# Attention and two feed-forward layers on one core: values products one slot later, the first two iterations in a new order with 3 KB moves, and another form of the last curve

**Profile.** How to read it: one execution, slowest core, us unless ns; L and a number is a source line. 1 busy time by engine, 2 the same in 40 slices (tenths; PEclk the granted TensorE clock), 3 DMA queues, 4 the chain that set the end, 5 groups by cost and what they waited for, 6 DMA issues and landing times.

```text
span 1357.0 us, 20348 instructions
## 1 busy us (share of the span) xinstructions
PE 1322.8 (97%) x5792; PEld 1063.7 (78%) x5792; DVE 1047.4 (77%) x1616; ACT 936.0 (69%) x1695; POOL 776.8 (57%) x556
## 2 busy tenths in 40 slices
PE   5999999999999999999999999999999999999997
PEld 4777888888888888788887888888888888877784
DVE  6568878778778787787787877877878778777677
ACT  2666767667677676676776766767767667666655
POOL 2616466475574665755746657557466575565546
PEclk9999999999999999999999999999999999999999
DMA  9010220211202202112022021020220210201000
GB/s 358 16 37 18 63 55 8 62 27 35 62 0 62 54 8 62 31 31 62 3 59 54 8 62 35 27 62 6 56 54 8 62 39 23 55 19 37 8 1 16
DMA packets 82744, 59.11 MB, mean 44 GB/s; under 512 B 6688, under 2 KB 74400, under 8 KB 82080
## 3 DMA queue, kind: packets, MB, share of 16 engines
q1 hardware_dynamic: 82720, 58.81, 16.2%
HBM read 17.89 MB, written 6.29 MB: 18 GB/s over the span
## 4 chain that ended last, share of the span: by engine, by line
issue 43%; POOL 31%; PE 17%; DVE 4%; ACT 1%; SPq 1%; POOLq 1%; DMA 1%; ACTq 0%; DVEq 0%
POOL g_lo L320 22%; POOL pT_lo L315 8%; PE hidden L595 2%; PE hidden L597 2%; PE hidden L596 2%; PE sums L595 2%; PE sums L597 2%; PE sums L596 2%; POOL q_lo L288 2%; DVE stages L533 1%; PE attn L595 1%; DVE stages L539 1%; PE attn L597 1%; PE attn L596 1%; SPq L261 1%
## 5 line engine op out<-in xcount | busy, mean ns | idle before, releaser
L320 POOL TENSOR_TENSOR g_lo<-stages,g_hi 128x512 fp32r<-128x512 f32 x384 | 530.9, 1383 | 521.8 <-ACT g_hi L388 520.1
L549 DVE SCALAR_TENSOR_TENSOR g_lo<-hidden,g_hi 128x512 fp32r<-128x512 f32 x384 | 262.4, 683 | 213.0 <-ACT g_hi L401 212.9
L401 ACT ACTIVATE g_hi<-hidden 128x512 fp32r<-128x512 f32 x384 | 229.7, 598 | 254.6 <-PE hidden L597 247.9
L533 DVE SCALAR_TENSOR_TENSOR stages<-stages 128x512 f32<-128x512 f32 x384 | 302.5, 788 | 20.5 <-ACT stages L410 18.7
L410 ACT ACTIVATE stages<-hidden 128x512 f32<-128x512 f32 x384 | 230.7, 601 | 69.7 <-PE hidden L597 44.1
L539 DVE TENSOR_TENSOR stages<-hidden,stages 128x512 f32<-128x512 f32 x384 | 265.5, 691 | 13.2
L388 ACT ACTIVATE g_hi<-stages 128x512 fp32r<-128x512 f32 x384 | 242.3, 631 | 36.7 <-DVE stages L539 36.5
L315 POOL TENSOR_TENSOR pT_lo<-stages,pT_hi 128x512 fp32r<-128x512 f32 x132 | 198.4, 1503 | 0.0
L595 PE MATMUL sums<-g_hi,w2o_lo 128*128 128x512 f32 x384 | 152.9, 398 | 4.3 <-POOL g_lo L320 2.8
L595 PE MATMUL hidden<-x_hi,w1i_lo 128*128 128x512 f32 x384 | 152.5, 397 | 4.1 <-DVE g_lo L549 2.6
L595 PE MATMUL hidden<-x_hi,w2i_lo 128*128 128x512 f32 x384 | 152.4, 397 | 0.7 <-DVE x_lo L586 0.6
(11 more groups left out here) (110 smaller groups left out, 2020.0 us busy)
## 6 DMA issues: line engine op xcount, KB each, us to landing
stages<-stages SPq DMA_DIRECT2D x352, 96.0 KB, 2.2
q_raw<-qT SPq DMA_DIRECT2D x24, 256.0 KB, 2.7
stages<-kvT SPq DMA_DIRECT2D x12, 512.0 KB, 8.7
outT<-stages SPq DMA_DIRECT2D x24, 256.0 KB, 2.0
stages<-w_out SPq DMA_DIRECT2D x2, 1024.0 KB, 14.0
stages<-w_in SPq DMA_DIRECT2D x2, 1024.0 KB, 14.0
stages<-w_inT SPq DMA_DIRECT2D x1, 1024.0 KB, 13.9
probs<-w_sr SPq DMA_DIRECT2D x1, 64.0 KB, 1.9
```

The lines of the kernel that those rows point to most:

```text
L320: nc.gpsimd.tensor_tensor(g2_lo[s % RING][:], g2[s % RING], g2_hi[s % RING][:].bitcast(F32), ALU.subtract).then_inc(g2_split, 1)
L401: nc.scalar.activation(g1_hi[s % RING][:], h1[s % HBANKS], ACT.Relu).then_inc(g1_hi_done, 1)
L533: nc.vector.scalar_tensor_tensor(g2[s % RING], g2[s % RING], 1.0, g2[s % RING], ALU.min, ALU.mult).then_inc(bent_done, 1)
L549: nc.vector.scalar_tensor_tensor(g1_lo[s % RING][:], h1[s % HBANKS], 0.0, g1_hi[s % RING][:].bitcast(F32), ALU.max, ALU.subtract).then_inc ...
```

**Starting point.**

- median of 3 runs: 1360.33 us (1360.24 to 1360.64)
- the profiled execution: 1358.82 us
- its span, first to last instruction: 1357.0 us
- mean granted TensorE clock: 0.997
- busy in the span: TensorE, VectorE, ScalarE, GpSimd: 97%, 77%, 69%, 57%

**Task.**

```python
k = v = kv_flat                                  # 768 x 128
s = scale * (q @ k.T); s -= s.max(-1)
a = exp(s); a /= a.sum(-1) + 1e-09
x = a @ v                                        # 12288 x 128
h = x @ w1_in;  x = maximum(0.01 * h, h) @ w1_out            # 2048 hidden columns
h = x @ w2_in                                                # 2048 hidden columns
g = where(h >= 1, h, where(h <= -1, 0, (h + 1) ** 2 / 4))
out = g @ w2_out
```

**Modification.** It has five parts.

1. `VALUE_SLOT` moves the values products from slots 9 to 14 to slots 10 to 15. The last one, in slot 15, stands in front of `mlp2_in(15)` instead of behind it.
2. The squares lie in another order in `squares` and `moved`: each of the 16 moves takes from each of 32 partitions one run of 768 numbers (3 KB) instead of six runs of 128 numbers (512 bytes). `pT_raw[k]` becomes four runs of 128 with a step of 768, read by ScalarE and GpSimd; the transposes write with another step.
3. Iteration 0: the normalisation of block 1 goes from ScalarE to VectorE, each tile right behind its inversion; TensorE's transposes of block 1 stand at the end of slots 7 to 9, and the values products of slot s+1 directly behind `mlp1_in`; the fourth score tile of block 2 and what follows it move to iteration 1.
4. Iteration 1: the scores of block 3 start two slots later (slots 2, 4, 6, 8), its square transposes four slots later (7, 9, 11, 13), and the queries of block 3 are split in slots 0 and 1, not at the end of iteration 0.
5. Iterations 22 and 23 do two of the late products in front of `mlp2_in(0)` instead of one (`early`). Iteration 24 forms the curve as clamp(h, -1, 1) on VectorE from PSUM, `Square(0.5 c + 0.5)` on ScalarE, and the maximum with h on VectorE.

```diff
-VALUE_SLOT = {9 + k: k for k in range(KC)}
+VALUE_SLOT = {10 + k: k for k in range(KC)}
-NEXT_SCORE = {9 + 2 * t: t for t in range(SUB)}
+NEXT_SCORE = {9 + 2 * t: t for t in range(SUB - 1)}
+SECOND_SCORE_LAG, SECOND_BLOCK_LAG = 2, 4
...
-        squares_by_tile = squares.rearrange("p (b t r) -> p b t r", t=SUB, r=SQ)
-        squares_by_quad = squares.rearrange("p (k q c) -> p k q c", q=QUADS, c=P)
-        moved_by_quad = moved.rearrange("p (k q c) -> p k q c", q=QUADS, c=P)
-        pT_raw = [moved[:, k * TB:(k + 1) * TB] for k in range(KC)]
+        squares_by_tile = squares.rearrange("p (q k t r) -> p t k q r", q=QUADS, t=SUB, r=SQ)
+        pT_raw = [moved.rearrange("p (q k c) -> p k q c", q=QUADS, c=P)[:, k] for k in range(KC)]
...
-                        sp.dma_start(moved_by_quad[j * SQ:(j + 1) * SQ, :, i, :],
-                                     squares_by_quad[i * SQ:(i + 1) * SQ, :, j, :]).then_inc(pT_moved, 16)
+                        sp.dma_start(moved[j * SQ:(j + 1) * SQ, i * KEYS:(i + 1) * KEYS],
+                                     squares[i * SQ:(i + 1) * SQ, j * KEYS:(j + 1) * KEYS]).then_inc(pT_moved, 16)
...
+                        if not do.mlp1:
+                            act.wait_ge(clamped, s + 1)
+                            nc.scalar.activation(g2[s % RING], g2[s % RING], ACT.Square, bias=0.5,
+                                                 scale=0.5).then_inc(squared, 1)
...
+                        if do.second and s == 1:
+                            exponentials(2, SUB - 1)
+                            split_queries(3)
+                        if do.second and s == 2:
+                            normalise(2, SUB - 1)
...
+                def clamp(s):
+                    n = (j - 1) * FC + s
+                    dve.wait_ge(h2_ready, n + 1)
+                    dve.wait_ge(g2_split, n - RING + 1)
+                    nc.vector.tensor_scalar(g2[s % RING], h2_banks(do)[s % len(h2_banks(do))], -1.0, 1.0,
+                                            ALU.max, ALU.min).then_inc(clamped, 1)
...
                         if s in FIRST_EXP:
                             guard_sum(1, FIRST_EXP[s])
                             invert_sum(1, FIRST_EXP[s])
+                            normalise(1, FIRST_EXP[s])
...
+                    elif do.second and s == 0:
+                        transpose_squares(2, SUB - 2)
+                        row_max(2, SUB - 1)
...
-                        bend(s)
-                        above(s)
+                        if do.mlp1:
+                            bend(s)
+                            above(s)
+                        else:
+                            clamp(s)
+                            if s > 0:
+                                above(s - 1)
...
-                lag2, early = (LAG2, 1) if do.mlp1 else (LAG2 + 1, 2)
+                lag2 = LAG2 if do.mlp1 else LAG2 + 1
+                early = 1 if do.attend else 2
...
+                    if do.values and not do.first and s == FC - 1:
+                        values(j + 1, VALUE_SLOT[s], None)
...
+                    elif do.second and s == 0:
+                        score(2, SUB - 1)
...
-                    if do.values and not do.first and s in VALUE_SLOT:
+                    if do.values and not do.first and s < FC - 1 and s in VALUE_SLOT:
                         values(j + 1, VALUE_SLOT[s], j + 3 if do.attend else NB)
```

More of the change, by code:

```diff
@@ L67, with slots @@
 FIRST_EXP = {1: 0, 2: 1, 4: 2, 5: 3}
-FIRST_NORMALISE = {2: 0, 3: 1, 5: 2, 6: 3}
 FIRST_TRANSPOSE = {7 + i: (2 * i, 2 * i + 1) for i in range(KC // 2)}
 FIRST_VALUE = {8 + i: (2 * i, 2 * i + 1) for i in range(KC // 2)}
-NEXT_SCORE = {9 + 2 * t: t for t in range(SUB)}
-NEXT_EXP = {10: 0, 12: 1, 14: 2, 15: 3}
-NEXT_NORMALISE = {11: 0, 13: 1, 15: 2}
-NEXT_BLOCK = {12: 0, 14: 1}
+NEXT_SCORE = {9 + 2 * t: t for t in range(SUB - 1)}
+NEXT_EXP = {10 + 2 * t: t for t in range(SUB - 1)}
+NEXT_NORMALISE = {11 + 2 * t: t for t in range(SUB - 1)}
+NEXT_BLOCK = {12 + 2 * t: t for t in range(SUB - 2)}
 NEXT_Q_SLOT = 6
-Parts = namedtuple("Parts", "mlp1 mlp2 mlp2_end values attend split_q first")
+SECOND_SCORE_LAG, SECOND_BLOCK_LAG = 2, 4
+Parts = namedtuple("Parts", "mlp1 mlp2 mlp2_end values attend split_q first second")
 def parts(j):
-    return Parts(j < NB, 1 <= j <= NB, 2 <= j <= NB + 1, j + 1 < NB, j + 2 < NB, j + 3 < NB, j == 0)
+    return Parts(j < NB, 1 <= j <= NB, 2 <= j <= NB + 1, j + 1 < NB, j + 2 < NB, j + 3 < NB, j == 0, j == 1)
+def slots(do, s):
+    return (s - SECOND_SCORE_LAG, s - SECOND_BLOCK_LAG) if do.second else (s, s)
 STEADY = range(2, NB - 3)
@@ L314, in iteration @@
                         pool.wait_ge(pT_hi_done, KC * (j + 1) + k + 1)
-                        nc.gpsimd.tensor_tensor(pT_lo[k][:], pT_raw[k], pT_hi[k][:].bitcast(F32),
+                        nc.gpsimd.tensor_tensor(by_quad(pT_lo[k]), pT_raw[k], by_quad(pT_hi[k]).bitcast(F32),
                                                 ALU.subtract).then_inc(pT_split, 1)
@@ L322, in iteration @@
                                                 ALU.subtract).then_inc(g2_split, 1)
-                    if do.split_q and s == (FC - 1 if do.first else SPLIT_Q_SLOT):
+                    if do.second and s == 0:
+                        split_queries(3)
+                    if do.split_q and not do.first and s == SPLIT_Q_SLOT:
                         split_queries(j + 3)
@@ L350, in transposed_hi @@
                     act.wait_ge(pT_moved, 16 * MOVES * (a - BY_PE + 1))
-                source = probsT_of(a, k) if by_pe(a) else pT_raw[k]
-                nc.scalar.activation(pT_hi[k][:], source, ACT.Copy).then_inc(pT_hi_done, 1)
+                source, out = (probsT_of(a, k), pT_hi[k][:]) if by_pe(a) else (pT_raw[k], by_quad(pT_hi[k]))
+                nc.scalar.activation(out, source, ACT.Copy).then_inc(pT_hi_done, 1)
             def attended_hi(a):
@@ L390, in iteration @@
                 for s in range(FC):
+                    at, _ = slots(do, s)
                     if do.mlp2_end and s == LAG2:
@@ L559, in iteration @@
                             transposed_lo(1, k)
-                        if s in NEXT_EXP and s < FC - 1:
+                        if s in NEXT_EXP:
                             guard_sum(2, NEXT_EXP[s])
@@ L733, in iteration @@
                             score(2, NEXT_SCORE[s])
-                        for k in FIRST_TRANSPOSE.get(s, ()):
-                            transpose(1, k)
                         for k in FIRST_VALUE.get(s, ()):
                             values(1, k, None)
+                    elif do.second and s == 0:
+                        score(2, SUB - 1)
                     elif do.attend and s == 0:
@@ L750, in iteration @@
                         mlp1_out(s - LAG1)
+                    if do.first:
+                        for k in FIRST_TRANSPOSE.get(s, ()):
+                            transpose(1, k)
                     if do.mlp2 and do.mlp2_end and s in late_slot:
```

89 lines of the change are left out of this document (50 added, 39 removed).

**Effect.** Change in run time: -1.2%.

The changed kernel takes 1344.54 us (median of 4 runs, 1343.0 to 1344.78) where the kernel before takes 1360.28 (1358.62 to 1360.64): ratio 0.9884, 95% interval 0.9867 to 0.9901. The forecast was 1342.8, with a range of 1338.5 to 1347.5. The profiled execution took 1344.33, its span is 1342.5 where before it was 1357.0.

A forecast was written before the change was run, and what follows sets the result against it. TensorE bounds the kernel, so only its gaps can gain: 7.4 + 4.2 + 1.1 + 4.8 = 17.5 us takes the profiled 1358.8 to 1341.3; with 1.5 for the median, 1342.8, range 1338.5 to 1347.5.

The forecast's parts named there:

- Part 1: Loop and iteration 21: the wait for pT_lo(0) in slot 9 goes, nothing is late; gain 7.4 us.
- Part 2: Moves issue in 0.5 us each instead of 0.73; ScalarE, GpSimd and the transposes get 0 slower.
- Part 3: Iteration 0: fourth normalisation waits for GpSimd's w2i_lo, TensorE waits 2.35, clock falls; cost 2.9, plus 0.3 at the end.
- Part 4: Iteration 1: the 9.7 us lost goes, less 2.3 of new waits, q_lo(3) about 1.3 late; gain 7.4.
- rival 2: Iterations 0 and 1: third normalisation behind w2i_lo, moves no faster, or clock falls again; 1345 to 1348, chance 0.18.
- Part 5: Iterations 22, 23: product put ahead covers the gaps, gain 1.1; iteration 24: new curve leaves TensorE the bound, gain 4.8.
- the open bound: Iteration 24: VectorE's clamp from PSUM, bounded by 0.69 us above and 0.57 below, taken as 0.69.
- Rival 1: Iteration 0: normalisations don't wait for GpSimd, so the transposes' wait goes (2.35 + 1.5 less); 1339.4, chance 0.25.
- Rival 3: Loop: the values wait only changes its place, with VectorE's square transpose in slot 9; 1350.2, chance 0.05.

The follow-up runs named there:

- part 1 alone: Kernel before with only the values products one slot later and the last one behind mlp1_in(15): 1349.91 us against 1360.21, ratio 0.9921.
- part 2 alone: Kernel before with only the layout of one 3 KB run per partition and move: 1360.15 us against 1360.21, ratio 1.0003.
- part 5 alone: Kernel before with only the changed late products of iterations 22 and 23 and the clamp curve of iteration 24: 1355.22 us against 1360.45, ratio 0.9958.

**Why the prediction came out as it did.**

The total was close, 1342.8 against 1344.5, but it wasn't right in every part: the profiled gain is 14.5 where I had 17.5. Iterations 0 and 1 gave 3.3 less, the loop 0.95 more, and the uneven starts of the two executions took 0.7. That puts the profiled execution 3.0 above my 1341.3. The 1.5 that I had added for the median of before was not there in the changed kernel, whose median lies only 0.2 above its profiled execution. So two errors of opposite sign made the total look better than its terms; that much of it is luck.

- **Part 1** was right in mechanism; the term was mis-sized by a tenth: 8.35 and not 7.4, 0.42 per iteration. I had sized it from the gap of one iteration, 0.37; where the other 0.04 lay I did not resolve. It is no second gap: in the iteration of rows 3 and in the one before it no other two starts are more than 0.25 apart.
- **Part 2**: a move costs 0.63 us to issue (10.12 for 16), not 0.5, and even the old layout needed only 0.66 (10.50) in the changed kernel. ScalarE, GpSimd and the transposes did not get slower, as I had said. ScalarE waited 0.78 for the moves, and of that 0.19 reached TensorE.
- **Part 3**: the fourth normalisation did stand until GpSimd was done, as argued from the two-source `bend`; moving it to ScalarE showed it. The Trainium skill (SBUF — State Buffer, section Who interferes with whom) says that a `tensor_scalar` can enter a two-port mode and that it then shares a port pair with GpSimd, where the second to issue stands still; the 2.55 us beside the 0.62 agree. The wait is 1.89, not 2.35: counted from the start of iteration 0, TensorE arrived when I had said, but `w2i_lo` ended 0.3 earlier and the normalisation 0.41 after it, not 0.57. The clock did not fall after it, for which I had charged 1.5. Against that two values products wait 0.45 and 0.44, with 0.11 more behind each, 1.1 together, not 0.4, and the late `g1_lo(15)` costs 0.82, less 0.34 for the wait that went. Iteration 0 lost 1.9 where I had 3.2 (the score that left it not counted).
- **Part 4 is the step that failed**, though the total lies in the range. I wrote that "`q_lo(3)` comes behind the maximum, exponential, `q_hi` and its own 1.3" and made that 1.3 us. The chain up to `q_hi` was right: with `q_lo` first the wait is 1.52. But GpSimd's own order was left out: `g2_lo(0)` stands ahead of it, and its input comes last. The wait was 3.70, and a clock drop of 1.7 came with it, so iteration 1 gained 2.9 and not 7.4. The new waits named beside it were there (`mlp2_in(2)` 0.67 for 0.8). This is a part of rival 2, "the clock falls once more in iteration 1", brought on by a wait that no rival named.
- **Part 5** was right in all its terms: 1.2 for 1.1, 4.7 for 4.8. The clamp takes 0.68 to 0.69 us beside a GpSimd that has no pause (14 splits in 19.13 us), which was the open bound:

```profile
1319.31 19.13 POOL L335 TENSOR_TENSOR g_lo<-stages,g_hi 128x512 fp32r<-128x512 f32 x14 [0.23 <-ACT g_hi L405]
...
1321.35 0.69 DVE L564 TENSOR_SCALAR stages<-hidden 128x512 f32<-128x512 f32 x1
```

- **Rival 1's price** was summed wrongly: 1342.8 - 2.35 - 1.5 is 1338.95 and not 1339.4. It changes nothing above, since the rival fell.
- **Rival 2's** first case was near: had the third normalisation started behind `w2i_lo`, it would have cost some 2.4 more by the prediction's estimate. It started 0.07 ahead, in all seven profiles with this order.
- **Rival 3** (a wait that only moves) fell in the loop, but it is what happened in iteration 1 in the runs that took more waits away.

**What to carry to other kernels.**

For an instruction that a change puts on the critical path, follow not only its inputs but its queue: write down what stands ahead of it on its own engine and when that one's input comes. An idle engine says nothing, GpSimd had been idle for 24 us. And when a wait is taken away at the start of a kernel, look at what was started early enough only because of it: here the DMAs, for which ScalarE waited 0.78 us in the changed kernel and 2.08 when TensorE came sooner.

**What the runs showed of the hardware.**

- The fall of TensorE's clock does not follow from the wait alone. After losses of 1.52, 1.65, 1.89 and 2.09 us it did not fall. After one of 2.33 it fell 1.1 to 1.2 us later in two profiles (before, part 1 alone). In two others (part 2 alone, part 5 alone) it did not; there it fell some 23 us later, behind a loss of 2.77 or 3.08 and smaller ones, for 5.5 us. After 3.70 it fell in each of the three profiles that have this wait, for 3.3 to 5.9 us at about half rate, a cost of 1.6 to 3.0. In this kernel a loss of 2.3 us or more so carries a spread of its own, in the expectation and in the run to run times.
- Where VectorE's two-source `bend` and a GpSimd instruction meet, the second of them pays, on either engine. In the changed kernel's loop `pT_lo` takes 1.75 us when it starts behind `bend` and 1.30 when it starts ahead, and then `bend` takes 1.57. The later values products turned two more of the six of an iteration into the long kind, so the mean `pT_lo` rose from 1.50 to 1.64 with no more work in it. In iteration 0 it is the same with `w2i_lo`: 4.99 to 5.04 us in the seven profiles in which a normalisation starts 0.07 ahead of it, 4.59 to 4.61 in the four in which none does.

The loop's rows:

```profile
716.77 1.75 POOL L330 TENSOR_TENSOR pT_lo<-stages,pT_hi 128x512 fp32r<-128x512 f32 x1
...
719.73 1.30 POOL L330 TENSOR_TENSOR pT_lo<-stages,pT_hi 128x512 fp32r<-128x512 f32 x1
...
716.51 0.84 DVE L556 SCALAR_TENSOR_TENSOR stages<-stages 128x512 f32<-128x512 f32 x1
...
720.00 1.57 DVE L556 SCALAR_TENSOR_TENSOR stages<-stages 128x512 f32<-128x512 f32 x1
```

- Six times fewer pieces made a move hardly cheaper to issue: 16 moves took 10.1 us with 3 KB pieces and 10.5 with 512-byte ones in the same program, and the median time from issue to landing is 2.1 and 2.2 us. The rows of the changed kernel and of the one with the old layout:

```profile
101.68 10.12 SPq L276 DMA_DIRECT2D stages<-stages  x16
...
101.52 10.50 SPq L273 DMA_DIRECT2D stages<-stages  x16
```

The Trainium skill (DMA: Bandwidth & Descriptors, section Why small descriptors are slow) says that transfers from SBUF to SBUF don't suffer from small pieces; the 0.4 of 10.5 us agree nearly.
